# Attention in front of two expert layers: one group of mixes in a pair's step, entered over three steps

**Profile.** One profiled execution on the slowest core, in us unless ns is written; L12 is line 12 of the kernel. 1 busy time (PEld: TensorE's weight loads), 2 busy tenths in 40 slices (PEclk: granted clock), 3 DMA queues, 4 the chain that ended last, 5 costly groups with the idle time before them and its releaser, 6 DMA issues. The chain is left out here.

```text
span 1113.7 us, 22135 instructions
## 1 busy us (share of the span) xinstructions
PE 1093.4 (98%) x7402; PEld 974.3 (87%) x7403; DVE 767.3 (69%) x1409; ACT 609.0 (55%) x1445; POOL 360.6 (32%) x361
## 2 busy tenths in 40 slices
PE   8999999999989999999999899999999999999997
PEld 7666666666689999999999899999999999999997
DVE  7788888887785655565557875575579674674762
ACT  6878878788765655565556752341344442441440
POOL 6987888878420111011105103010012002000002
PEclk9999999999999999999999999999999999999999
DMA  4465645544247876787577341331331334331312
GB/s 129 121 175 173 197 144 145 167 145 124 71 125 209 216 194 172 206 214 198 166 199 195 93 141 45 114 106 51 107 107 44 114 107 149 108 107 49 111 41 99
DMA packets 207780, 149.66 MB, mean 134 GB/s; under 512 B 12446, under 2 KB 203550, under 8 KB 207718
## 3 DMA queue, kind: packets, MB, share of 16 engines
q1 hardware_dynamic: 203910, 133.80, 42.7%
q0 software_dynamic: 3568, 14.82, 4.4%
q10 hardware_dynamic: 240, 0.23, 0.1%
HBM read 128.29 MB, written 20.53 MB: 134 GB/s over the span
## 5 line engine op out<-in xcount | busy, mean ns | idle before, releaser
L2175 PE MATMUL qb<-BH,l_WH 128*128 128x448 f32 x504 | 184.7, 366 | 0.6 <-DVE quads L1981 0.6
L2176 PE MATMUL qb<-BL,l_WH 128*128 128x448 f32 x504 | 184.1, 365 | 0.0
L2177 PE MATMUL qb<-BH,l_WL 128*128 128x448 f32 x504 | 184.0, 365 | 0.0
L1877 ACT ACTIVATE l_WH<-stream 128x384 fp32r<-128x384 f32 x209 | 100.5, 515 | 124.5 <-PE ob L2198 102.3
L2113 POOL TENSOR_TENSOR quads<-quads 128x448 f32<-128x448 f32 x24 | 30.7, 1278 | 377.5 <-DVE quads L1981 377.5
L1981 DVE TENSOR_TENSOR quads<-qb,quads 128x448 f32<-128x448 f32 x168 | 100.0, 619 | 63.6 <-PE qb L2177 62.6
L1977 DVE TENSOR_TENSOR l_WL<-stream,l_WH 128x384 fp32r<-128x384 f32 x209 | 121.9, 601 | 20.0 <-ACT l_WH L1877 20.0
L855 ACT ACTIVATE PR<-sc,negmax 112x448 f32<-112x448 f32 x192 | 121.1, 645 | 14.0 <-DVE negmax L564 12.6
L1711 PE MATMUL yb<-HH,W2H 128*128 128x256 f32 (+1 forms) x384 | 113.1, 294 | 0.4 <-DVE W2L L1651 0.4
L2196 PE MATMUL ob<-l_WH,GH 128*128 128x384 f32 x336 | 112.5, 335 | 0.4 <-DVE Y L2061 0.4
L2198 PE MATMUL ob<-l_WH,GL 128*128 128x384 f32 x336 | 112.3, 334 | 0.0
(11 more groups left out here) (279 smaller groups left out, 2538.9 us busy)
## 6 DMA issues: line engine op xcount, KB each, us to landing
raw<-in_moe_w_dram SPq DMA_DIRECT2D x68, 384.0 KB, 5.2
stream<-in_moe_w_dram SPq DMA_DIRECT2D x48, 512.0 KB, 4.7
stream<-w_sums SPq DMA_DIRECT2D x92, 192.0 KB, 2.4
w_sums<-Sb SPq DMA_DIRECT2D x12, 768.0 KB, 6.5
stream<-in_moe_w_out_dram SPq DMA_DIRECT2D x48, 192.0 KB, 2.3
stream<-in_moe_w_val_dram SPq DMA_DIRECT2D x36, 192.0 KB, 2.7
stream<-in_moe_w_gate_dram SPq DMA_DIRECT2D x33, 192.0 KB, 2.6
raw<-in_q_dram SPq DMA_DIRECT2D x24, 224.0 KB, 3.2
```

Of the source, the lines that this page charges most:

```text
L2175: nc.tensor.matmul(bank, wh, bh, start=(k == 0), stop=False)
L2176: nc.tensor.matmul(bank, wh, bl, start=False, stop=False)
L2177: mm = nc.tensor.matmul(bank, wl, bh, start=False, stop=(k == 2))
```

**Timings so far.**

| | before |
| --- | --- |
| time, median of 3 runs | 1117.23 us (1116.78 to 1117.39) |
| profiled execution: own time / span | 1115.16 us / 1113.7 us |
| granted TensorE clock over the span | 0.997 |
| busy over the whole span: TensorE, VectorE, ScalarE, GpSimd | 98%, 69%, 55%, 32% |
| from 160 to 180 us, of 20 us: TensorE, VectorE, ScalarE, GpSimd | 20.00, 17.53, 15.69, 17.17 us |
| from 20 to 40 us, of 20 us: the same four | 18.23, 15.43, 16.07, 18.09 us |

**Computes.**

```
attention:  q, k: (4, 12, 448, 64), RMS-normalised over the last axis, times a gain each
            scores = q_n k_n^T / sqrt(64);  p = exp(scores - rowmax)
            x = (p / (sum p + 1e-9)) v          -> rows (1792, 768)
experts:    logits = x/(|x|+1e-6) . emb/(|emb|+1e-6) / tau;  one expert of 8 for each row, its softmax weight as gate
            x = gate * (relu(x w1[e]) w2[e])
last layer: out = (sigmoid(x w_gate) * (x w_val)) w_out
```

**Modification.** The order of work in an attention step is another one on every engine. TensorE takes all four mixes of pair n-2 in one group, right behind the first block of scores; the second and third block follow one another in the middle, the fourth ends the step, so that it stands before the first block of the next step. The turning of block 1 of the probabilities moves into the step after, and that of Q of pair n+2 into the end of step n. Steps -1 to 3 have lists of their own that lead into this order, and what was left of the last pairs goes to the end of the attention. GpSimd takes the norm first in its step, then the squares of x, and its weight sums are two in each step, no longer four in every second. The epsilon of the denominator is added by an instruction with two tensor inputs, on the same VectorE. V is loaded one step later. Some waits are added to what the new order needs.

```diff
             def step(it, n):                       # GpSimd
+                if n != -2:
+                    over_rms(it, n + 2)
                 x_squares(it, n - 3)
                 if n != -2:
-                    over_rms(it, n + 2)
                     squares(it, n + 3)
                 weight_quarters(it, n)
...
                         first_weight_sums(nc, c, pool, 4 * step + 1)
+                    else:
                         last_weight_sums(nc, c, pool, 4 * step + 2)
...
-                    nc.vector.tensor_scalar(rden[:, s, :, :], den[:, s, :, :], 1e-9, None, ALU.add).then_inc(den_step, 1)
+                        dve.wait_ge(x_ready, p - 1)
+                    nc.vector.scalar_tensor_tensor(out=rden[:, s, :, :], in0=den[:, s, :, :], scalar=1e-9, in1=den[:, s, :, :],
+                                                   op0=ALU.add, op1=ALU.max).then_inc(den_step, 1)
...
             def step(it, n):                       # VectorE, the steps of the loop
-                row_max(it, n, 0)
-                row_max(it, n, 1)
-                low(it, n + 1, 0, QL, QH, q_lo, q_hi)
-                b_copy(it, n - 1, 3)
-                if n > -1:
-                    sums(it, n + 2, 0)
-                    sums(it, n + 2, 1)
-                low(it, n + 1, 1, KL, KH, k_lo, k_hi)
-                row_max(it, n, 2)
-                x_rows_out(it, n - 2)
-                row_max(it, n, 3)
-                logits(it, n - 2)
-                b_copy(it, n, 1)
+                sums(it, n + 2, 0)
+                row_max(it, n, 0)
+                sums(it, n + 2, 1)
...
+                    low(it, n + 1, 0, QL, QH, q_lo, q_hi)
+                    b_copy(it, n - 1, 1)
+                    low(it, n + 1, 1, KL, KH, k_lo, k_hi)
+                    row_max(it, n, 1)
+                    row_max(it, n, 2)
+                    logits(it, n - 2)
+                    b_copy(it, n - 1, 3)
+                    x_rows_out(it, n - 2)
                 over_den(it, n - 1)
                 pair_squares(it, n - 3)
+                row_max(it, n, 3)
...
             def step(it, n):                       # ScalarE, the steps of the loop
-                a_copy(it, n - 1, 2)
-                b_copy(it, n - 1, 2)
-                high(it, n + 1, 0, QH, q_hi, q_turned)
-                exp(it, n, 0)
-                a_copy(it, n - 1, 3)
-                exp(it, n, 1)
-                high(it, n + 1, 1, KH, k_hi, k_turned)
-                out_T(it, n - 2)
-                a_copy(it, n, 0)
-                b_copy(it, n, 0)
-                exp(it, n, 2)
-                a_copy(it, n, 1)
+                    exp_head(it, n, 0, 0)
+                    a_copy(it, n - 1, 1)
+                    exp_head(it, n, 0, 1)
...
+                        high(it, n + 1, 1, KH, k_hi, k_turned)
+                    a_copy(it, n - 1, 2)
+                    out_T(it, n - 2)
+                    b_copy(it, n - 1, 2)
+                    a_copy(it, n - 1, 3)
...
+                    exp(it, n, 1)
+                    exp(it, n, 2)
+                    b_copy(it, n, 0)
...
+                        high(it, n + 2, 0, QH, q_hi, q_turned)
                 exp(it, n, 3)
+                if at != PAIRS - 1:
+                    a_copy(it, n, 0)
...
             def step(it, n):                       # TensorE
...
+                if at == 1:
+                    scores(it, n, 0)
+                    keep_busy(tqk, 7)
+                    scores(it, n, 1)
+                    turn_probs(it, n - 1, 2)
+                    turn(it, n + 1, 0)
+                    turn_probs(it, n - 1, 3)
+                    scores(it, n, 2)
+                    turn_a(it, n, 0)
+                    turn(it, n + 1, 1)
+                    turn_b(it, n, 0)
+                    scores(it, n, 3)
+                    return
                 scores(it, n, 0)
-                scores(it, n, 1)
+                for i in range(NT):
+                    mix(it, n - 2, i)
+                turn_probs(it, n - 1, 1)
+                turn(it, n + 1, 0 if at in (2, 3) else 1)
                 turn_probs(it, n - 1, 2)
-                turn(it, n + 1, 0)
-                turn_probs(it, n - 1, 3)
-                mix(it, n - 2, 2)
-                mix(it, n - 2, 3)
-                turn(it, n + 1, 1)
-                turn_probs(it, n, 0)
-                scores(it, n, 2)
-                scores(it, n, 3)
-                turn_rows(it, n - 2)
-                route(it, n - 2)
-                turn_probs(it, n, 1)
-                mix(it, n - 1, 0)
-                mix(it, n - 1, 1)
+                scores(it, n, 1)
+                scores(it, n, 2)
+                turn_a(it, n - 1, 3)
...
+                    route(it, n - 2)
+                    turn_b(it, n - 1, 3)
+                    turn_a(it, n, 0)
                 turn_rows(it, n - 2)
+                if at != 2:
+                    turn(it, n + 2, 0)
+                turn_b(it, n, 0)
+                scores(it, n, 3)
...
             last = PAIRS - 1
+            turn_probs(0, last, 1)
+            mix(0, last - 1, 0)
+            mix(0, last - 1, 1)
             turn_probs(0, last, 2)
```

More of the change, by code:

```diff
@@ L405, in weight_corners @@
                     load_corners(sp, 1, w_l2, c.raw0, c.raw0_in)
-                elif n >= 0 and n % 2 == 0:
+                elif n >= 0 and n % 2 == 1:
                     sp.wait_ge(c.w_sum, 4 * step)
@@ L412, in _ @@
             for n in range(-2, PAIRS):
-                load_v(0, n + 1)
+                load_v(0, n)
                 load_qk(0, n + 4)
@@ L530, in _ @@
             over_rms_of(nc.gpsimd, 0, 1).then_inc(first_normed[1], 1)
-            pipeline(step, -2, PAIRS, pool, {-2: emb_norm, 1: lambda: constants(nc, c, r, pool), 21: logits_early,
+            pipeline(step, -2, PAIRS, pool, {-2: emb_norm, 3: lambda: constants(nc, c, r, pool), 21: logits_early,
                                             22: shift_early})
@@ L602, in logits @@
                     dve.wait_ge(routed, p + 1)
+                    dve.wait_ge(den_step, 2 * p + 2)
                     over = rden[:, s, :, :].unsqueeze(3).to_broadcast([P, 2, NT, E])
@@ L651, in step @@
                     return
-                row_max(it, n, 0)
-                row_max(it, n, 1)
-                low(it, n + 1, 0, QL, QH, q_lo, q_hi)
-                b_copy(it, n - 1, 3)
-                if n > -1:
+                at = n if isinstance(it, int) else None
+                if at == -1:
+                    low(it, 0, 0, QL, QH, q_lo, q_hi)
+                    low(it, 0, 1, KL, KH, k_lo, k_hi)
+                    return
+                if at == 1:
+                    row_max(it, n, 0)
+                    row_max(it, n, 1)
@@ new lines, in step @@
+                    row_max(it, n, 3)
+                    over_den(it, n - 1)
+                    return
+                sums(it, n + 2, 0)
+                row_max(it, n, 0)
+                sums(it, n + 2, 1)
+                if at in (2, 3):
+                    b_copy(it, n - 1, 1)
+                    low(it, n + 1, 0, QL, QH, q_lo, q_hi)
+                    row_max(it, n, 1)
+                    row_max(it, n, 2)
+                    b_copy(it, n - 1, 3)
+                    low(it, n + 1, 1, KL, KH, k_lo, k_hi)
+                    logits(it, n - 2)
+                    x_rows_out(it, n - 2)
+                elif at == PAIRS:
+                    b_copy(it, n - 1, 3)
+                    x_rows_out(it, n - 2)
+                    logits(it, n - 2)
+                else:
+                    low(it, n + 1, 0, QL, QH, q_lo, q_hi)
+                    b_copy(it, n - 1, 1)
+                    low(it, n + 1, 1, KL, KH, k_lo, k_hi)
+                    row_max(it, n, 1)
+                    row_max(it, n, 2)
+                    logits(it, n - 2)
+                    b_copy(it, n - 1, 3)
+                    x_rows_out(it, n - 2)
@@ L665, in step @@
                 over_den(it, n - 1)
                 pair_squares(it, n - 3)
+                row_max(it, n, 3)
+                if at == PAIRS - 1:
+                    b_copy(it, n, 1)
             def emb_scale():
@@ L846, in _, with exp_head @@
         def _(act):
-            def exp(it, n, j):
+            def exp_head(it, n, j, h):
                 if there(it, n):
@@ L853, in exp @@
                         act.wait_ge(den_step, 2 * p - 2)
[L854 to L857, removed]
+                    nc.scalar.activation(PR[:, h, j, :], sc[j % 2][0:P, h, 0:S], ACT.Exp,
+                                         bias=negmax[:, s, j, h:h + 1],
+                                         accum_out=den[:, s, h, j:j + 1]).then_inc(exped, 1)
+            def exp(it, n, j):
+                for h in range(2):
+                    exp_head(it, n, j, h)
             def a_copy(it, n, j):
@@ L873, in high @@
                 if there(it, n):
-                    act.wait_ge(turned, 2 * it + n + 1)
+                    p = 2 * it + n
```

(105 more changed lines are left out.)

**Forecast.** TensorE was taken to bound the steady attention: 1117.2 us less 4.0 for one mix group per step, plus about 1.0 for the entry, gives 1114.2 us, range 1109 to 1120.5.

**Outcome.** About level: a run takes 0.24% more time than it did.

| | before | after |
| --- | --- | --- |
| time, median | 1117.07 us (1115.94 to 1118.32, 20 runs) | 1120.04 us (1115.31 to 1123.94, 20 runs) |
| ratio after / before | | 1.0024, 95% interval 1.0016 to 1.0031 |
| profiled execution: own time / span | 1115.16 / 1113.7 us | 1120.41 / 1118.9 us |
| granted TensorE clock over the span | 0.997 | 0.996 |
| TensorE, VectorE, ScalarE, GpSimd busy | 98, 69, 55, 32% | 98, 69, 55, 32% |

The account below looks back on a forecast made before the run.

Parts of the forecast that it names:

- TensorE bounds the steady step, and one group of mixes (products with V) saves about 0.19 us: Steady attention: TensorE has no gap; one mix group instead of two saves 0.19 us a step, 4.0 us over some 21.
- The entry costs 1 to 2 us, taken as 1.0 in the sum: First attention steps: TensorE idles waiting on other engines while put-off work lengthens the end; 1 to 2 us charged.
- The shorter epsilon saves time on an engine with slack and changes nothing at the end: VectorE's epsilon addition in attention: saves time only on an engine with over 2 us slack in 20; no end-time change.
- Slack of 2 us in 20: Steady attention: engines other than TensorE have over 2 us of slack in 20; VectorE is busy 17.53 of 20 us.
- My strongest way to the other side: Score banks: maximum and exponential too near bank's next use; TensorE waits 0.4 us in 21 steps, 8.4 us; slower overall 0.28.
- The spread weight sums and GpSimd's order change nothing: GpSimd's list in attention: its order and spread weight sums save time only within over 2 us slack; no end-time change.

**Why the prediction was wrong.**

**The main cause.** The new step saves time in the steady part, but the entry into it and VectorE's addition of the epsilon take it back. By TensorE's timeline, the 19 steps from step 4 to step 22 saved 4.5 us, two long steps among them gave back 1.6 us, and the entry and the end cost 4.0 us, so the product with V of the last pair started 1.1 us late. With the routing products of the entry steps 2 and 3 moved and the epsilon left out, and nothing else, the changed kernel went from a ratio of 1.0025 to 0.9987 against the kernel before: from slower by 0.25% to faster by 0.13%. Each alone brought it to even (1.0002 and 1.0005).

**TensorE bounds the steady step, and one group of mixes (products with V) saves about 0.19 us: right.** A step fell from 11.72 to 11.48 us, 0.24 us, with no other engine in the way when the epsilon was left out. The sixteen products of the one group took 3.16 us up to the next instruction, where the two groups of eight took 1.65 us each: 0.14 of the 0.24 us. The other 0.10 us lies among the turnings and scores around them and was not told apart. I had put 4.0 us in the sum for 21 steps; 19 steps saved 4.5 us without the two long ones' loss.

**The entry costs 1 to 2 us, taken as 1.0 in the sum: the step that failed most.** Entry and end cost 4.0 us. Step 4 began 0.51 us later than before, although two mixes and a turning had been put off, and from the start of step 23 to the last pair's mixes it took 3.45 us more. What I had charged did come: step 1, rid of 2.55 us of work, became only 1.55 us shorter, a loss of 1.0 us. What I had put at nothing was the order inside the next two steps and the end. In steps 2 and 3, K of the next pair is turned so late that the routing products behind it stood still for 0.97 and 0.93 us, and the two steps took 26.6 us, before 24.5. With those products moved behind the turned rows, they took 25.35 us. The end grew by 0.9 us beyond the work that was put off, 0.76 us of it a wait of TensorE for a copy by ScalarE in the last step; what makes that copy late was not tested.

**The shorter epsilon saves time on an engine with slack and changes nothing at the end: wrong.** It did not become shorter. In the kernel before, the addition took 0.35 and 0.94 us in turn; in the new order it falls among GpSimd's squares and takes 0.8 to 1.85 us once it has met them. Additions of 0.8 to 0.9 us cost a step at most 0.08 us. Twice in the loop the addition took 1.3 and 1.8 us, the row maximum was late by over a microsecond, and TensorE waited 0.50 and 0.99 us. Slack of 2 us in 20 is an average: in this place of VectorE's list there were about 0.7 us, since additions 1.2 and 1.7 us longer than the shortest cost TensorE 0.50 and 0.99 us. With the epsilon left out the two long steps were gone and the last pair's mixes came 1.4 us earlier. The place in the order is enough for such a step: in its old form, with one tensor input, the addition again took 0.8 to 1.3 us, one step was long (12.01 us), and the ratio was 1.0015. Whether the form with two inputs adds to it was not settled. My strongest way to the other side, 0.4 us of waiting in each step because maximum and exponential come too close to the next use of their bank of scores, had the right engines, but not the size or the place: it came as two waits in the loop, both for a copy out of the bank of turned probabilities. The measured 1120.0 us lies inside my range of 1109 to 1120.5, but no step of the sum leads there, so that is luck.

**The spread weight sums and GpSimd's order change nothing: not so either, in the other direction.** With both put back as they were, the changed kernel took 1124.96 us against 1119.91. TensorE then waited for GpSimd's norm in three long steps of the loop, and the entry step 2 took 16.7 us. Which of the two parts of GpSimd's list matters was not separated.

**What is left open.** The 1.1 us at the last pair's mixes are less than the 3 us by which the median rose. The rest lies behind the attention and differs from execution to execution. In two executions of the same changed kernel the clock from 310 to 320 us was 0.66 and 1.00. In the first, the 36 dummy products that stand in front of the experts took 6.72 us (before: 5.73; in the second: 4.12) and what waits behind them came about 1 us late. In both, TensorE waited 1.0 us in all for expert weights that arrived late, which the one trace of the kernel before does not show, nor the one with both edits. That the new attention makes these more frequent was not shown by a run.

**What to carry to other kernels.**

When a steady step is rearranged, cost the lists that lead into it and out of it instruction by instruction; here they lost 4.0 us, nearly all of the 4.5 us that 19 shorter steps gave. An instruction of 0.2 us on VectorE can wait for a whole GpSimd instruction and pass that wait on, so look at what GpSimd runs beside it, not at VectorE's average slack. A part of a change that looks idle, like GpSimd's order here, may be what the rest stands on: undo it alone before calling it neutral.

**What the runs showed of the hardware.**

The addition of the epsilon, on 112 partitions and 8 elements, took 0.15 us alone. Beside GpSimd it took up to 1.85 us with two tensor inputs, and up to 1.30 us in the loop with one (2.44 us once, in step 2). Each addition of 0.8 us or more, in either form, ended 0.01 to 0.11 us behind the end of a GpSimd instruction. The Trainium skill, "SBUF — State Buffer", section "Who interferes with whom", says that a VectorE instruction with two inputs in SBUF contends with a GpSimd instruction that reads SBUF, and that a tensor_scalar can contend as well when its operands allow a two-port mode; the traces agree (115.74 beside 115.73 us, 92.73 beside 92.71 us). The reciprocal, which has one input, took 0.19 or 0.20 us in all 24 places when the addition was left out, 17 of them in the midst of the squares. The same section of the Trainium skill says that an instruction with at most one input in SBUF, outside the two-port modes, does not contend; the reciprocal fits that, if it is such an instruction, which no run here shows.

The wait can pass over the end of one GpSimd instruction: the addition that began at 114.41 us did not get in between the first and the second square, at about 114.7 us, but only behind the second. The starting point alone does not tell which it will be. The four additions ahead of it began 0.84, 0.73, 0.79 and 0.68 us behind the start of the squares, took 0.22, 0.33, 0.28 and 0.38 us and ended with the first square; this one began 0.72 us behind and took 1.33 us. A wait that stays short for four steps need not stay so.
